# Spreading four loads between stores, and a denser spacing of W_out's pieces, behind attention

**Trace summary.** One profiled execution on the slowest core, in us unless ns is written; L12 is line 12 of the kernel. 1 busy time (PEld: TensorE's weight loads), 2 busy tenths in 40 slices (PEclk: granted clock), 3 DMA queues, 4 the chain that ended last, 5 costly groups with the idle time before them and its releaser, 6 DMA issues.

```text
span 755.9 us, 12647 instructions
## 1 busy us (share of the span) xinstructions
PE 739.1 (98%) x4358; PEld 595.1 (79%) x4359; DVE 360.1 (48%) x761; ACT 296.7 (39%) x674; POOL 146.0 (19%) x190
## 2 busy tenths in 40 slices
PE   7999999999999999999999999999999999999997
PEld 4556777788877887797888788888787879999984
DVE  5777554465446442013435465555655352352641
ACT  5567565455445543234423222132221131342550
POOL 3136565233222221100020000000000032212221
PEclk9999999999999999999999999999999999999999
DMA  4345777545554522546756566666653117777771
GB/s 128 98 125 164 209 207 224 150 132 151 145 163 140 145 85 72 149 134 166 216 180 187 160 181 165 199 166 177 184 157 99 57 40 249 230 235 245 234 235 56
DMA packets 97537, 121.60 MB, mean 161 GB/s; under 512 B 13842, under 2 KB 60706, under 8 KB 97480
## 3 DMA queue, kind: packets, MB, share of 16 engines
q1 hardware_dynamic: 94664, 116.50, 52.8%
q0 software_dynamic: 1920, 3.77, 1.5%
q10 hardware_dynamic: 896, 0.59, 0.2%
HBM read 89.09 MB, written 31.31 MB: 159 GB/s over the span
## 4 chain that ended last, share of the span: by engine, by line
PE 92%; DMA 3%; ACT 2%; DVE 2%; issue 2%; POOL 0%; SPq 0%; DVEq 0%; POOLq 0%; ACTq 0%
PE ps_x L1809 9%; PE ps_x L1811 9%; PE ps_x L1810 9%; PE ps_h L1727 9%; PE ps_hid L1981 9%; PE ps_h L1729 8%; PE ps_h L1728 8%; PE ps_o L1710 6%; PE ps_t L1684 5%; PE ps_y L1992 2%; PE ps_y L1994 2%; PE ps_y L1993 2%; PE ps_s L1635 2%; PE ps_s L1672 2%; PE ps_s L1671 2%
## 5 line engine op out<-in xcount | busy, mean ns | idle before, releaser
L1727 PE MATMUL ps_h<-xh,win_h 128*128 128x512 f32 (+1 forms) x320 | 124.3, 388 | 5.1 <-ACT act L1083 4.9
L1729 PE MATMUL ps_h<-xh,win_l 128*128 128x512 f32 (+1 forms) x320 | 118.4, 370 | 0.0
L1728 PE MATMUL ps_h<-xl,win_h 128*128 128x512 f32 (+1 forms) x320 | 118.1, 369 | 0.0
L1809 PE MATMUL ps_x<-wout_h,g_hi 128*128 128x512 f32 x288 | 114.0, 396 | 0.0
L1811 PE MATMUL ps_x<-wout_h,g_lo 128*128 128x512 f32 x288 | 112.3, 390 | 0.0
L1810 PE MATMUL ps_x<-wout_l,g_hi 128*128 128x512 f32 x288 | 112.1, 389 | 0.0
L1069 ACT ACTIVATE prob<-ps_s,neg_max 128x128 f32<-128x128 f32 (+3 forms) x144 | 79.0, 550 | 59.5 <-DVE neg_max L1290 42.5
L1290 DVE TENSOR_REDUCE neg_max<-ps_s 128x1 f32<-128x128 f32 (+3 forms) x144 | 71.1, 509 | 58.0 <-PE ps_s L1672 36.2
L1083 ACT ACTIVATE act<-ps_h 128x512 f32<-128x512 f32 (+1 forms) x80 | 44.3, 554 | 106.3 <-PE ps_h L1729 100.0
L1330 DVE TENSOR_TENSOR g_lo<-g_raw,g_hi 128x512 fp32r<-128x512 f32 x72 | 49.5, 687 | 66.9 <-ACT g_hi L1093 66.8
L1727 PEld LDWEIGHTS ps_h<-xh,win_h 128*128 128x128 f32 x320 | 60.3, 189 | 18.2 <-issue 4.7
(11 more groups left out here) (205 smaller groups left out, 1098.5 us busy)
## 6 DMA issues: line engine op xcount, KB each, us to landing
g_raw<-hidden SPq DMA_DIRECT2D x72, 256.0 KB, 3.9
hidden<-act SPq DMA_DIRECT2D x64, 256.0 KB, 2.6
w_sb<-in_w SPq DMA_DIRECT2D x32, 512.0 KB, 5.0
w_two<-in_w SPq DMA_DIRECT2D x32, 512.0 KB, 4.6
k_raw<-in_k_t SPq DMA_DIRECT2D x40, 144.0 KB, 3.1
x2rows<-x SPq DMA_DIRECT2D x18, 256.0 KB, 2.4
out<-x SPq DMA_DIRECT2D x18, 256.0 KB, 2.6
w_stage<-in_w_in SPq DMA_DIRECT2D x16, 256.0 KB, 3.0
```

The source lines that it names most:

```text
L1727: e.matmul(dst, win_h[:, f, kc, :], xh[m][:, kc, :], start=kc == 0, stop=False)
L1728: e.matmul(dst, win_h[:, f, kc, :], xl[m][:, kc, :], start=False, stop=False)
L1729: last = e.matmul(dst, win_l[:, f, kc, :], xh[m][:, kc, :], start=False, stop=kc == KC - 1)
L1809: e.matmul(dst, hi, wout_h[:, f, :], start=f == 0, stop=False)
```

**Old kernel.**

| | before |
|---|---|
| median of 3 runs | 757.16 us (756.45 to 758.13) |
| profiled execution, its time | 757.67 us |
| span in its profile | 755.9 us |
| TensorE matmuls busy | 739.1 us, 98% of the span |
| VectorE busy | 360.1 us, 48% |
| ScalarE busy | 296.7 us, 39% |
| transfers | 121.60 MB, mean 161 GB/s |
| granted TensorE clock | 0.999 |

**Computes.**

```python
x = attn_out.transpose(0, 2, 1, 3).reshape(2304, 512)
h = x @ w_in                    # 512 -> 2048
g = np.maximum(0.01 * h, h)
x = g @ w_out                   # 2048 -> 512
# mixture of 8 experts on x: rows with x @ w_skip > 0, argmax of x @ w_gate,
# out = x + gate * (relu(x @ w1[e]) @ w2[e])
```

**Change tried.** The four loads of the first tile no longer stand in a row ahead of the stores. They stand behind the stores of groups 2, 4, 6 and 8. The loads five to eight move from behind groups 16, 20, 24 and 28 to behind groups 19, 23, 27 and 31. W_out's pieces are split behind every third group while the groups are 256 wide (five pieces, where it was every fourth and four pieces), and behind three of four groups after that (where it was every group); the last piece moves from behind group 27 to behind group 30.

```diff
@@ def w_out_at(n):
     if n < FC:
-        return n // 4 if n % 4 == 3 else None
-    f = n - FC + FC // 4
-    return f if f < FC else None
+        return n // 3 if n % 3 == 2 else None
+    f, again = divmod(3 * (n - FC), 4)
+    return FC // 3 + f if again != 3 and FC // 3 + f < FC else None
@@ SyncE, behind attention
-            for j in range(RAW_RING):
-                load_hidden(j)
             for n in range(N_HID - N_ATT_HID):
                 if n >= 1 and w_out_at(n - 1) is not None and w_out_at(n - 1) + 2 < FC:
                     load_w_out(w_out_at(n - 1) + 2)
                 store_hidden(N_ATT_HID + n)
-                if n % 4 == 0 and n >= 16:
-                    load_hidden(RAW_RING + (n - 16) // 4)
+
+                if n % 2 == 0 and 2 <= n < 2 + 2 * RAW_RING:
+                    load_hidden((n - 2) // 2)
+                if n % 4 == 3 and n >= 19:
+                    load_hidden(RAW_RING + (n - 19) // 4)
```

**Predicted.** TensorE was taken as the bound from the end of attention to the projection. From 757.16 us, 2.8 us of its waits go and 0.5 us of late stores come: 754.9 us, range 753.6 to 757.0 us.

**Effect.** Change in run time: -0.36%.

| | before | after |
|---|---|---|
| median (lowest to highest) of 7 runs each | 757.29 us (756.45 to 758.65) | 754.87 us (753.86 to 755.92) |
| ratio, 95% interval | | 0.9964 (0.9953 to 0.9975) |
| span of the profiled execution | 755.9 us | 754.2 us |
| last copy of attention to last copy of all | 70.57 us | 67.62 us |
| last copy of all to the end of the span | 373.1 us | 373.1 us |

The change makes the kernel faster: by 2.42 us in the medians, by 2.7 us by the ratio (757.29 x 0.0036), with 1.9 to 3.6 us as its interval.

The account below looks back on a forecast made before the run.

Parts of the forecast that it names:

- The bound of the stretch: From attention's end (about 313 us) to the projection (382.6 us), TensorE bounds, idling 1.8, 0.2 and 0.8 us for ScalarE's late copies.
- The burst and the fifth load as causes: Behind attention: four loads in a row cost TensorE 1.8 us, the fifth load behind group 16's store 0.8 us; both go.
- These 2.8 us are all that the change can give back: TensorE's idle times between attention and projection, 1.8, 0.2 and 0.8 us, are the whole possible gain; the projection has none.
- I keep 0.5 us for such waits: Groups 2 to 9 share 11.5 us with four loads and three W_out pieces; late stores there add 0.5 us.
- W_out's spacing: Groups 2 to 9 get three W_out pieces; the last, behind group 30, is still ready before the projection's fourth step.
- The way to a slower kernel: Stores between loads and W_out pieces land late, three times at 1.8 us: 759.8 us; chance of over 0.2% slower 0.06.

**Why the prediction was right, and where two of its terms were off.**

**The main cause.** The kernel won 2.4 to 2.7 us because two things in the queue of transfers, a burst of four loads and a load that had to wait, no longer delay the stores and loads behind them. With nothing but the activation loads moved, W_out left as it was, TensorE's loss behind attention fell from 4.01 to 0.22 us and the time was 754.15 us against 757.91 us of the kernel before it. The first was the burst of four loads ahead of the stores. It filled the transfer engines, 91% busy from 317 to 321 us in the windows of the kernel before (us, busy us and count of PE, of PEld, which is its weight loads, of DVE, ACT and POOL, which is GpSimd, then the granted clock, transfer share and GB/s):

```profile
317.00:321.00 4.00, 2.41 (x21) 2.21 (x19) 0.00 (x0) 0.23 (x1) 0.00 (x0) 1.00 0.91 300
```

The first store behind it took 5.37 us to land, and TensorE lost 2.06 us. That store was also issued about 1.1 us late: it stands at 315.31 us behind a copy of 313.85 us, where the store of the last narrow group, issued at 338.2 us, follows its copy of 337.80 us after 0.4 us. The two parts weren't tried apart. With the burst alone spread out, the loss of the stretch fell by 2.22 us. The second was the fifth load, which waited 4.2 us in the queue for a low half. With the loads five to eight alone moved to later places, TensorE lost nothing more where it had lost 1.43 us.

**The bound of the stretch: right.** The prediction said that TensorE bounds the stretch from the end of attention to the projection with W_out, that a late copy by ScalarE is its only wait, and that the projection behind has no wait of TensorE. After the change TensorE has no wait there from 383 to 605 us, and from the last copy to the end of the span it is 373.1 us before and after.

**The burst and the fifth load as causes: right.** The prediction named both with the place, and each held when undone by itself. The Trainium skill, page "DMA: Bandwidth & Descriptors", section "Anatomy of one DMA — SWDGE (gpsimd) path", says that a transfer's wait for a semaphore happens on the sequencer that issues it and not in the transfer engines. The section follows a transfer that GpSimd issues; the trace agrees for SyncE's queue: in the kernel before, the fifth load was issued at 345.74 us and the W_out piece behind it only at 346.11 us, though its staging buffer was free from 342.4 us on, and ScalarE waited 4.45 us for it.

**"These 2.8 us are all that the change can give back": mis-sized.** The prediction added up the listed waits of TensorE, 1.8, 0.2 and 0.8 us. Measured from start to start of the matmuls the loss was 3.97 us, and the stretch agrees (70.57 us, against the 66.56 us of its 32 groups without a wait). Each listed wait leaves out what the modelled end of the last matmul covers (0.16 us) and the late matmul behind the restart (0.11 us), and one stop of 0.22 us has no wait listed. The whole change won 2.95 us here, more than the 2.8 us that were called all there was.

**"I keep 0.5 us for such waits": mis-sized.** This was the allowance for stores that land late between loads and W_out pieces. The new order of transfers left 1.06 us of loss in one trace and 1.47 us in its repeat, over twice the allowance. The way it does so was named, a store that lands late in the crowded 256-wide groups (5.17 us for the one that the copy of group 6 waited for).

The two errors point in opposite directions. 2.8 - 0.5 = 2.3 us was predicted, 3.97 - 1.06 = 2.9 us was there in the trace, and the time, 754.87 us against a predicted 754.9 us, agrees better than the terms do: part of that agreement is luck.

**W_out's spacing: taken as harmless, and not quite.** The prediction counted it only as a third W_out piece in the crowded groups, within the 0.5 us, with its last piece ready in time; the last part held, as TensorE has no wait in the projection. Alone the new spacing does win time (756.03 us against 757.91 us), since the first low half comes a group sooner and the fifth load then waits 1.5 us and not 4.2 us. Next to the moved loads that gain is already had, and the kernel with only the loads moved lost 0.22 us where the whole change lost 1.06 and 1.47 us. The times, 754.15 us for the one and 754.87 and 755.01 us for the other, lean the same way with overlapping intervals.

**The way to a slower kernel didn't come.** The prediction had it as three stores as late as the one behind the burst, 1.8 us each, for 759.8 us. Late stores came, and cost 1.06 us in all, 1.47 us in the repeat.

**What stays open.** Why exactly the rest is lost. A version that never puts a load of activations and a W_out piece between the same two stores still lost 1.08 us, so that neighbourhood isn't it; the number of transfers in the 16 narrow groups fits (a W_out piece for every third group beside the spread loads lost over 1 us in three traces, one for every fourth 0.22 and 0.34 us in two) and wasn't tested by itself. The mean load alone doesn't explain it: in the kernel before, a store right behind a W_out piece took 4.81 us with the transfer engines 49 and 48% busy around it.

**What to carry to other kernels.**

In a queue that works in program order, look for the entry that waits, and charge it with all that stands behind it: the 4.2 us that one load waited showed up as waits of ScalarE for another tensor, which invites a new schedule for that tensor where it needs none. Two parts of a change that cure the same wait don't add, so run the parts alone and one of them left out before keeping both. To size a loss on TensorE, subtract the pitch from start to start of its matmuls, or measure a stretch against its floor; the listed waits were 2.8 us here where 3.97 us were lost.

**What the runs showed that I had not expected.**

Two staging buffers kept up with one 256 KB piece for each group of 2.72 us: with the loads moved and W_out split behind every group, ScalarE didn't wait once for a piece, where before it waited nine times for 12.4 us in all.

A store of 128 KB took from 1.8 to over 5 us to land in these traces, and not only behind the burst. In the whole change the transfer engines were 82% busy from 321 to 325 us. There the copy of group 6 waited 2.18 us, and TensorE, which can run one group ahead, lost 0.84 us of that. The window of after around it (columns as in the window above):

```profile
321.00:325.00 4.00, 3.99 (x34) 3.78 (x32) 0.69 (x1) 0.99 (x3) 0.00 (x0) 1.00 0.82 216
```
